# Attention and two expert stages on one core: the place of the first weight load, the parts of the x stores, and products of ones in TensorE's waits

**Profile.** The page is one execution under the profiler, slowest core; times in us unless marked ns, Lnnn a source line. Parts: engine busy times, 40 slices in busy tenths (PEclk is TensorE's granted clock), DMA queues, the critical chain, the costliest instruction groups (busy, mean ns, idle before and its releaser), DMA issues.

```text
span 1406.3 us, 21870 instructions
## 1 busy us (share of the span) xinstructions
PE 1247.8 (89%) x7584; PEld 1001.0 (71%) x7584; DVE 980.6 (70%) x2363; ACT 447.0 (32%) x804; POOL 383.6 (27%) x324
## 2 busy tenths in 40 slices
PE   6888619898999999999999218999999999999996
PEld 5787517787888888888887116677777777777884
DVE  2676793777667677776678687888888888886621
ACT  2665532222222222222222022333232323233421
POOL 2244436747523361743000001111111111111110
PEclk8999859999999999999999558999999999999998
DMA  9999328695415151551110032332323231414100
GB/s 212 253 279 293 134 56 307 223 372 171 150 46 160 51 158 38 166 161 51 39 39 23 8 127 67 119 96 93 111 78 126 70 135 53 149 40 150 46 30 19
DMA packets 70119, 172.22 MB, mean 122 GB/s; under 512 B 11624, under 2 KB 30136, under 8 KB 69376
## 3 DMA queue, kind: packets, MB, share of 16 engines
q1 hardware_dynamic: 46576, 108.61, 25.5%
q0 software_dynamic: 11344, 40.02, 8.8%
q10 hardware_dynamic: 12096, 22.19, 4.8%
HBM read 129.42 MB, written 41.37 MB: 121 GB/s over the span
## 4 chain that ended last, share of the span: by engine, by line
PE 73%; DMA 8%; DVE 8%; POOL 6%; issue 2%; ACT 2%; SPq 0%; POOLq 0%; ACTq 0%; DVEq 0%
PE bank L759 53%; PE bank L831 4%; PE bank L777 4%; POOL w_lo L594 3%; DMA x_rows<-xrow 2%; DMA xst<-x_rows,tok_i 2%; PE bank L887 2%; PE bank L824 2%; PE o_ps L727 1%; PE kv_ps L685 1%; DMA x_sorted<-xst 1%; DMA q_sb<-in_q 1%; POOL w_hi L592 1%; DMA w_sb<-in_moe_w 1%; PE bank L814 1%
## 5 line engine op out<-in xcount | busy, mean ns | idle before, releaser
L1386 DVE SCALAR_TENSOR_TENSOR bank<-bank,factor,wg2b 128x512 f32<-128x512 f32 x336 | 254.5, 758 | 10.4
L1352 DVE TENSOR_TENSOR hT_lo<-bank,hT_hi 128x512 fp32r<-128x512 f32 x150 | 96.4, 684 | 171.0 <-ACT hT_hi L1093 170.0
L1050 ACT ACTIVATE h<-bank 128x512 f32<-128x512 f32 x166 | 99.4, 599 | 311.2 <-PE bank L759 307.1
L759 PE MATMUL bank<-w_hi,xT_hi 128*128 (+1 forms) x600 | 175.7, 415 | 8.2 <-POOL w_lo L594 4.3
L649 POOL DMA_INDIRECT xg<-y_rows,gat_i x40 | 39.5, 988 | 493.2 <-DVE sca_i L1509 380.0
L759 PE MATMUL bank<-w_lo,xT_hi 128*128 (+1 forms) x600 | 173.7, 405 | 0.0
L759 PE MATMUL bank<-w_hi,xT_lo 128*128 (+1 forms) x600 | 167.3, 400 | 0.0
L759 PE MATMUL bank<-w_hi,hT_hi 128*128 (+1 forms) x600 | 159.9, 408 | 6.0 <-DVE score L1389 4.5
L759 PE MATMUL bank<-w_lo,hT_hi 128*128 (+1 forms) x600 | 158.8, 401 | 0.0
L759 PE MATMUL bank<-w_hi,hT_lo 128*128 (+1 forms) x600 | 155.5, 398 | 0.0
L594 POOL TENSOR_TENSOR w_lo<-w_sb,w_hi 128x1024 fp32r<-128x1024 f32 x56 | 134.4, 2399 | 4.5
(11 more groups left out here) (257 smaller groups left out, 1790.5 us busy)
## 6 DMA issues: line engine op xcount, KB each, us to landing
w_sb<-in_moe_w SPq DMA_DIRECT2D x112, 512.0 KB, 5.5
y_rows<-y ACTq DMA_DIRECT2D x43, 256.0 KB, 2.9
x_sorted<-xst SPq DMA_DIRECT2D x41, 260.0 KB, 5.3
xg<-x_sorted ACTq DMA_DIRECT2D x41, 260.0 KB, 2.7
x_rows<-xrow POOLq DMA_DIRECT2D x16, 585.0 KB, 7.8
k_sb<-in_k SPq DMA_DIRECT2D x16, 576.0 KB, 19.6
v_sb<-in_v SPq DMA_DIRECT2D x16, 576.0 KB, 18.7
q_sb<-in_q SPq DMA_DIRECT2D x8, 1152.0 KB, 20.5
```

What stands on the lines that cost most here:

```text
L759: mm = pe.matmul(ps, a[:, i % chunks, :], b[:, i % chunks, cols], start=(i == 0), stop=(i == 3 * chunks - 1))
L1050: act.activation(h[:, half * HALF:(half + 1) * HALF], h_ps[half][:, :], ACT.Copy if short else ACT.Relu).then_inc(s_h, 1)
L1352: dve.tensor_tensor(hT_lo[:, half * 4:(half + 1) * 4, :].rearrange("p a b -> p (a b)"), th_ps[half][:, :], hT_hi[:, half * 4:(half + 1) * ...
L1386: ch.link(dve.scalar_tensor_tensor(out=prod_ps[:, :], in0=y1_ps[t % 2][:, :], scalar=factor[:, t:t + 1], in1=wg2b[:, e, :], op0=ALU.mult, ...
```

**Old kernel.**

| what | value |
|---|---|
| time, median of 3 | 1413.93 us (1410.87 to 1417.98) |
| the profiled execution, its own time | 1408.05 us |
| the profiled execution, span | 1406.3 us |
| TensorE busy | 1247.8 us (89%) |
| VectorE busy | 980.6 us (70%) |
| GpSimd busy | 383.6 us (27%) |
| the chain that ended last | PE 73%, DMA 8%, DVE 8%, POOL 6% |
| granted clock 120 to 135 us, 145 to 150 us | 1.00, 0.63 |
| granted clock 190 to 210 us | 0.50 |
| granted clock 780 to 850 us | 0.50 |

**Task.**

```python
kv = np.einsum('bhsd,bhse->bhde', k, v)              # 8 batches, 8 heads, 576 rows, 64
out = np.einsum('bhsd,bhde->bhse', q, kv)
x = out / np.sqrt(np.mean(out * out, -1, keepdims=True) + 1e-06) * g_norm
...
# first layer: logits = x @ w_gate, e_idx = argmax, for each expert e
h = np.maximum(x[mask] @ w1[e], 0.0)                 # 512 -> 1024
out[mask] = gate_w[mask, None] * eom[mask, e, None] * (h @ w2[e])
...
# second layer: order = np.argsort(-logits.flatten())
for idx in order:
    tok, e = (int(idx) // E, int(idx) % E)
    if assigned[tok] >= 0 or counts[e] >= cap:       # cap = N // E = 576
        continue
    assigned[tok] = e
    counts[e] += 1
```

**Change tried.** SyncE issues the two loads of the first expert's weights only when the last part of the sixth batch's x has been stored (`B - 2` stores of that part). x is stored in three parts of two steps, and VectorE's waits follow. TensorE gets `kept_running(times)`: products of ones in half precision, 128x512, into a PSUM bank that nobody reads at that time, issued ahead of a wait: in the routing (5, 4 and then 20), behind each step of the first search (2 and 7 in turn; 1, 3 and 16 behind the last three), and behind the first eight steps of the second search (2 and 7 in turn, 12 behind the last).

```diff
--- before.py
+++ after.py
@@ -74,6 +74,7 @@
     T2 = -(-CAP // P)
     LAST = CAP - (T2 - 1) * P
     NT2 = E * T2
+    X_PARTS = 3
     MIDDLE = S * B // 2 - PT * CT // 2
     DIGIT = 4
     R = 32 // DIGIT
@@ -245,7 +246,7 @@
         s_zs = sem("z_selected")
         s_ez = sem("expz_done")
         s_fa = sem("factor_ready")
-        s_xst = [sem(f"x_stored{c}") for c in range(2)]
+        s_xst = [sem(f"x_stored{c}") for c in range(X_PARTS)]
         s_dve = sem("dve_chain")
         s_pool = sem("pool_chain")
         s_tot = sem("totals_ready")
@@ -502,10 +503,11 @@
                 sp.wait_ge(s_xs[i], nth * 16)
                 sp.dma_start(x_sorted[t * P:(t + 1) * P, :], xst[i][:, :]).then_inc(s_xo[i], 16)
 
+            sp.wait_ge(s_xst[X_PARTS - 1], 16 * (B - 2))
             for n in range(2):
                 load_half(0, n, s_wl)
             sp.wait_ge(s_fa, 1)
-            for n in range(2):
+            for n in range(X_PARTS):
                 sp.wait_ge(s_xst[n], 16 * B)
             for b in range(B):
                 sp.dma_start(x_rows[b * S:(b + 1) * S, DM:XW].rearrange("(p c) n -> p c n", c=CT),
@@ -594,7 +596,7 @@
                 pool.tensor_tensor(w_lo[:, e % 2, cols(i)], w_sb[:, e % 2, cols(i)], w_hi[:, 1 - e % 2, cols(i)].bitcast(F32),
                                    ALU.subtract).then_inc(s_split, 1)
 
-            third = CT // 2
+            part = CT // X_PARTS
             for b in range(B):
                 pool.wait_ge(s_rin, b + 1)
                 for c in range(CT):
@@ -602,12 +604,12 @@
                     pool.tensor_tensor(xv, xv, rin[b % 2][:, c * H:(c + 1) * H].unsqueeze(2).to_broadcast([PT, H, D]),
                                        ALU.mult).then_inc(s_xn, 1)
                     pool.wait_ge(s_xn, b * CT + c + 1)
-                    if c % third == third - 1:
-                        n = c // third
+                    if c % part == part - 1:
+                        n = c // part
                         wait_pos(pool, s_xst[n], b * 16)
-                        pool.dma_start(x_rows[b * S:(b + 1) * S, :].rearrange("(p c) n -> p c n", c=CT)[:, n * third:(n + 1) * third, :],
-                                       xrow[b % 2][:, n * third:(n + 1) * third, :]).then_inc(s_xst[n], 16)
-            for n in range(2):
+                        pool.dma_start(x_rows[b * S:(b + 1) * S, :].rearrange("(p c) n -> p c n", c=CT)[:, n * part:(n + 1) * part, :],
+                                       xrow[b % 2][:, n * part:(n + 1) * part, :]).then_inc(s_xst[n], 16)
+            for n in range(X_PARTS):
                 pool.wait_ge(s_xst[n], 16 * B)
 
             def gather_x(t):
@@ -729,6 +731,11 @@
                     mm.then_inc(s_o, 1)
 
 
+            def kept_running(times):
+                for _ in range(times):
+                    pe.matmul(th_ps[1][:, :], ones_h[:, :], ones_h[:, :].unsqueeze(1).to_broadcast([P, 4, P]),
+                              start=True, stop=True)
+
             pe.wait_ge(s_tot, 1)
             pe.matmul(bank[0][0:PT, 0:E], before[0:PT, 0:PT], tot[:, :], start=True, stop=True)
             pe.matmul(bank[1][:, 0:E], ones[0:PT, :], tot[:, :], start=True, stop=True).then_inc(s_base, 1)
@@ -739,6 +746,7 @@
             for g in range(G1):
                 for n, gs in enumerate(ROUTED):
                     if g == gs.start:
+                        kept_running((0, 5, 4)[n])
                         pe.wait_ge(s_ohb, n + 1)
                         pe.wait_ge(s_rar, n + 1)
                 mm = pe.matmul(bank[2][:, 0:2 * T1], ohb[0:PT, g, :] if g < T1 else ohx[:, g - T1, :],
@@ -832,6 +840,7 @@
                     mm.then_inc(s_th, 1)
 
 
+            kept_running(20)
             pe.wait_ge(s_par, 1)
             pe.sem_inc(s_l2, 1)
 
@@ -875,6 +884,7 @@
 
             cps, aps = sel_ps
             dps = cps[:, 2 * P:2 * P + GROUP * NTH]
+            IN_WAIT = {SUMS: 1, TOTALS: 3, TIES: 16}
 
             def search(kk, n):
                 pe.wait_ge(s_sel, kk * STEPS + (n + 1))
@@ -966,8 +976,10 @@
 
             for n in range(STEPS):
                 search(0, n)
+                kept_running(IN_WAIT.get(n, 2 if n % 2 == 0 else 7))
             for n in range(LISTED + 1):
                 search_and_list(1, n)
+                kept_running(12 if n == LISTED else 2 if n % 2 == 0 else 7)
             y_rows_in(0, 0, 0)
             for kk in range(E):
                 phase(kk // 2, kk % 2)
@@ -1201,8 +1213,8 @@
                 if e is not None:
                     x = e * CT + c
                     dve.wait_ge(s_o, x + 1)
-                    if c % 3 == 0:
-                        wait_pos(dve, s_xst[c // 3], (e - 1) * 16)
+                    if c % (CT // X_PARTS) == 0:
+                        wait_pos(dve, s_xst[c * X_PARTS // CT], (e - 1) * 16)
                     dve.tensor_tensor(xrow[e % 2][:, c, 0:DM].rearrange("p (a b n) -> p a b n", a=2, b=2), o_cols(x, 0, P),
                                       g_sb[:, :, :].rearrange("p a d -> p (a d)").unsqueeze(1).unsqueeze(1).to_broadcast([PT, 2, 2, P]),
                                       ALU.mult).then_inc(s_oe, 1)
```

**Outcome.** The edit saved 1.1% of the run time.

The changed kernel takes 1398.75 us (median; 1397.74 to 1401.39), the kernel before beside it 1414.24 us: a ratio of 0.9893, 95% interval 0.9863 to 0.9922, so 15.5 us less. In a second comparison the same pair gave 1398.55 and 1412.93 us, a ratio of 0.9903 (0.9871 to 0.9935). The forecast was 1399.

The account below looks back on a forecast made before the run. Bounds: VectorE's 9.4 us wait for a store of x, and TensorE's low clock in routing and search. 9.4 + 1.5 + 0.5 + 3.5 + 1.5 - 1.5 = 15 us gave 1399 us, with 1391 to 1407 for 8 times in 10.

Parts of the forecast that it names:

- The stall and the clock beside it: Late attention: moving the load removes nearly all of VectorE's 9.4 us store wait; o_ps, k and v products gain about 1.5.
- The later load is still in time.: First expert's weights: ScalarE reads them only at 174.5 us, so loading behind the sixth batch's stores costs nothing.
- The routing: Routing: products of ones save at most 0.5 us on the chain, as GpSimd's splitting of the second expert's weights follows.
- The search: Search before the second stage: faster counts save 3.5 us; seven products of ones at 1.2 GHz overrun their wait, minus 1.5.
- twelve such rounds: Search: about 0.3 us saved in each of some twelve rounds, 3.5 us in all.
- The second stage's first products: Start of second stage: four products taking 2.04 us halve, but TensorE then waits for VectorE; 1.5 us counted.
- The sum: Whole kernel: 9.4 + 1.5 + 0.5 + 3.5 + 1.5 - 1.5 = 15 us saved, giving 1399 us.
- the main term: Late attention: moving the load behind the sixth batch's stores removes nearly the whole 9.4 us VectorE wait.

Follow-up runs that it names:

- the version with the finer wait: Changed kernel, but a first-stage tile's first product waits for four weight pieces and its second for all eight: 1392.13 us, again 1394.07 us.

**Why the prediction was right.**

**The main cause.** The better part of the gain comes from attention, where a 4 MB load of weights no longer shares the DMA engines with a store of x that VectorE needs landed before it can reuse the buffer. Moving this load alone, with x still stored in two parts and nothing else changed, took the kernel from 1410.54 to 1402.28 us, 8.3 us. In the profiles VectorE's long wait (until 141 us in the kernel before) fell from 7.75 us to 2.16 us with the load alone and to 1.00 us in the changed kernel.

**The stall and the clock beside it, forecast 9.4 + 1.5 = 10.9 us.** Attention's last products start 9.3 us earlier in the changed kernel, 157.69 against 167.01 us. The mechanism was right, and the size a little high: the 9.4 us were two waits together, of which the first, 1.64 us, ended at 118.1 us, before the load was issued, and VectorE keeps 2.0 us of waits for stores in that stretch. The products of o_ps on the chain went from 2.13 to 1.10 us, as forecast. The Trainium skill says in "DMA: Bandwidth & Descriptors", section "Queues, rings and completion order", that each DMA engine takes turns between the queues that have work, a packet at a time. The trace of the kernel before agrees for the second half of the store's 14.05 us: from 134.3 to 141.3 us 160 packets of the loads' queue and 154 of the store's passed, with 2.15 MB and 0.86 MB in them. It doesn't for the first half: from 127.3 to 133.3 us 834 packets of the loads passed and none of the store. With the load moved only 10 packets of the store passed in its first 6.2 us either, and it took 9.1 us in all. So about 5 of the 14.05 us are the work of the weights' load; why the store's first packet came so late behind the loads of q, k and v stays open.

**What the third part does.** The forecast gave it no term of its own, and beside the later load it has none in the medians: 1402.46 us with it, 1402.28 without (in the profiles attention's last products started at 156.9 to 160.2 us with three parts and at 160.1 and 161.0 with two, a lead that the medians don't show). Alone, with the load early, it gained 7.7 us. In that profile the fifth batch's first part was issued at 125.19 us and landed after 8.8 us, where before it was issued at 127.30 us and landed after 14.05 us. The two are substitutes for each other. The move is the safer: with three parts and the early load one profile had a longest wait of 1.1 us and another, where the load was issued 2.8 us sooner, 5.1 us. And in a version in which TensorE's first product of a tile waits for half of its expert's weight pieces only, putting the load back cost 3.6 us (1397.67 against 1394.07 us).

**"The later load is still in time."** True within a microsecond or two, but by luck and not by margin. The step compared ScalarE's first use in the old trace, 174.5 us, with an unstated landing time; in the new one ScalarE came at 164.4 us and stood 0.95 us for the weights, and 0.58 to 2.45 us in other profiles of kernels with this load. One batch later in the same order cost 18.5 us (1417.06 against 1398.55 us), because ScalarE's Exp for the routing stands behind its copies of the weights.

**The routing, forecast 0.5 us.** The last products of the lists took 0.67 us on the chain and not 1.05. In this pair of profiles the lead grew by 2.0 us between attention's last products and the first stage; the other 1.6 us arose in VectorE's steps in between, and their cause stays open. The first tiles ran ahead (a lead of 13.0 us at the second tile against 11.3 at the first) and lost it again by the seventh (11.4), as said: they only reach their next wait sooner. In the first stage that wait is for low parts of weights, and at the third expert it swallowed 3.7 us of lead in one execution. That such a wait could also eat the gain from attention was not in the forecast.

**The search, forecast 3.5 - 1.5 = 2.0 us; measured 0.7 and 2.0 in two profiles.** A round went from 3.83 to 3.53 us, just the 0.3 forecast. But twelve such rounds was wrong: the kernel before has six rounds of 3.83 us, all in the first search, so 1.8 us; the steps of the second search take 4.45 us and more. In the first profile of the changed kernel the first search's first round cost 0.7 us (4.97 against 4.27) and the second's too (5.14 against 4.45), since 16 products of ones ended 3.86 us before the next count was ready and the clock fell. In its second profile the first search's first round cost nothing (4.26 us). Over all profiles the stretch from the first count to the second stage's first transposes took 67.1 to 67.2 us without products of ones (five kernels) and 65.2 to 66.8 us with them (nine). So the forecast's 2.0 us is the best that was seen and not what is usual.

**The second stage's first products, forecast 1.5 us; shown 1.6 us the other way in one pair of profiles.** Four products fell from 2.04 to 1.16 us, but TensorE then stood 2.02 us for VectorE, the clock fell, and a count took 0.72 us again. Over all profiles, from the last transposes of the first stage to the seventh of the second, which takes in the search, the kernels with products of ones (a differing number of them) took 181.0 to 184.3 us (mean 182.6 of nine), those without 182.8 to 184.9 (mean 184.0 of five). That is 1.4 us for search and first tiles together, and taking the products of ones out of the version with the finer wait cost 1.4 us of time (1395.49 against 1394.07 us), in itself not clear of noise. The forecast gave all of them 4.0 us, and this is its weakest term.

**The sum.** 15 us was forecast, 15.5 and 14.4 measured in two comparisons. The single parts come to less: 8.3 us for the load, 0 for the parts on top, 0.6 to 1.4 for the products of ones, some 10 us, and the two profiles differ by 10.3. The kernel with load and parts but no ones had a ratio of 0.9940 (0.9918 to 0.9962), the changed kernel 0.9903 (0.9871 to 0.9935) on another chip; the intervals overlap. Executions of one kernel differ by 9 to 10 us (1393.4 to 1402.1 in the changed kernel, 1404.8 to 1415.2 in the one before). So the place and the mechanism of the main term were right, but that the sum came out at 15 is in part luck: the products of ones were sized at about three times their worth or more, and the four to five microseconds that the parts don't account for stay open.

**What to carry to other kernels.**

Ask what a large load shares its time with: 4 MB that nobody needed for over 50 us (issued at 118.3 us, first read at 174.5) delayed a store that somebody was waiting for, and one more semaphore wait ahead of its issue won 8 us. Then look whom the moved load serves, and in which order that engine does its work: here there was no room on the late side, as ScalarE already stood up to 2.45 us for the weights. Products of ones that leave a part of the wait open may not hold the clock (with 3.86 us left open it fell before the next count in one profile, and only behind it in another), and their gain counts only where TensorE's next wait isn't on another engine. And where a product waits for all pieces of a set of which it uses half, splitting the wait is worth more (6.4 us here) than the clock.

**What the runs showed of the hardware.**

The length of a wait didn't decide alone whether TensorE's clock fell. The same last wait of 2.41 us, behind the same products, left the clock up in the kernel before and down in the changed one (TensorE in order of time, the kernel before and then the changed one):

```profile
1391.78 0.47 PE L777 MATMUL bank<-w_hi,hT_hi 128*128 128x512 f32 x1 [2.41 <-DVE hT_hi L1367]
1392.09 2.02 PE L777 MATMUL bank<-w_lo,hT_hi 128*64 128x512 f32 x8
1393.94 1.80 PE L777 MATMUL bank<-w_hi,hT_hi 128*128 128x512 f32 x7
```

```profile
1379.93 0.47 PE L785 MATMUL bank<-w_hi,hT_hi 128*128 128x512 f32 x1 [2.41 <-DVE hT_hi L1379]
1380.24 2.86 PE L785 MATMUL bank<-w_lo,hT_hi 128*64 128x512 f32 x8
1382.90 2.54 PE L785 MATMUL bank<-w_hi,hT_hi 128*128 128x512 f32 x7
```

That is some 1.5 us at the end for nothing that the change did to this place. Of the fourteen profiles of this study five kept the clock up there and nine lost it, with and without products of ones on either side. A group of seven 128x512 products of ones took 3.17 us at the lower level and 1.68 us at the upper, so a group sized for one level overruns its wait at the other.
